# A mixture-of-experts kernel: one table entry per tile for the weights to prepare, and output rows stored one turn later

### What is the reference?

```python
expert_idx = np.argmax(logits, axis=1)
gate_w = probs[np.arange(N), expert_idx]
for e in range(E):                                  # E = 8
    mask = expert_idx == e
    h = np.maximum(x[mask] @ w1[e], 0.0)            # 512 -> 1024
    out[mask] = gate_w[mask, None] * (h @ w2[e])    # 1024 -> 512
...
g = x @ w_gate; silu = g * (1.0 / (1.0 + np.exp(-g))); val = x @ w_val
return (silu * val @ w_out).astype(np.float32)
```

### Which lines change?

Before, a turn of ScalarE or VectorE reads three table entries (new expert or not, the count that its waits use, the slot) ahead of the W2 pieces and three more ahead of the W1 pieces. After it, one entry holds the number of the expert where its weights are to be prepared, and 0 elsewhere; the slot is worked out inside the branch, and the semaphore on which VectorE waits starts higher by 8, so that the same number serves both waits. What a turn has read for W1 is kept for the W2 pieces of the next turn (`carry`), except where that next turn is the first of a loop's body, the first behind a loop, or under a branch. The store of a turn's output rows moves from the turn's end to the next turn, behind the activation of x (`x_high`) and ahead of the weight pieces. What the final call does for the last tiles is widened by one store.

```diff
         def expert_tiles(eng, step, finish):
 
             for t in range(4):
-                step(t, t, 0, t, unit_of(t - 2))
+                step(t, t, 0, t, unit_of(t - 2), t >= 2)
             with eng.Fori(1, 6, 1) as m:
                 t = eng.snap(m * 4)
                 h = eng.snap(m * 2)
                 for r in range(4):
                     step(t + r, r, t, r,
-                         Unit("w", t + (r - 2), h + (r // 2 - 1), r % 2, h + (r // 2 - 2), r % 2))
+                         Unit("w", t + (r - 2), h + (r // 2 - 1), r % 2, h + (r // 2 - 2), r % 2), r > 0)
             for t in range(24, 32):
-                step(t, t % 4, t - t % 4, t % 4, unit_of(t - 2))
+                step(t, t % 4, t - t % 4, t % 4, unit_of(t - 2), t > 24)
             used = tiles_used(eng)
             with eng.Fori(NT // 4, MT // 4, 1) as m:
                 t = eng.snap(m * 4)
...
 
         def next_weights(eng, t):
 
-
-            return (eng.value_load(tile_tab[0:1, 2, bass.ds(t, 1)], min_val=0, max_val=1),
-                    eng.value_load(tile_tab[0:1, 0, bass.ds(t, 1)], min_val=0, max_val=E - 2),
-                    eng.value_load(tile_tab[0:1, 3, bass.ds(t, 1)], min_val=0, max_val=1))
-
-        def half_split(eng, todo, part, a):
-
-            new, between, other = todo
-            with eng.If(new == 1):
+            return eng.value_load(tile_tab[0:1, 2, bass.ds(t, 1)], min_val=0, max_val=E - 2)
+
+        def half_split(eng, first, part, a):
+
+            with eng.If(first > 0):
+                other = eng.snap((first + 1) % 2)
                 for c in range(HC):
-                    part(other, between, c, a)
+                    part(other, first, c, a)
 
         def fixed(v, n):
 
...
             fill(zeros[:, :], 0.0)
             fill(cinc[:, 0:1], 0.0)
             pool.sem_inc(w2_low, HC)
+            for a in range(2):
+                pool.sem_inc(part_high[a], HC)
             pool.wait_ge(consts, 8)
             pool.affine_select(out=ident[:, :], in_=ident[:, :], compare_op=ALU.not_equal, fill=1.0, base=0,
                                pattern=[[-1, P]], channel_multiplier=1).then_inc(consts, 1)
...
                 act.dma_start(ys_v[:, bass.ds(t - 1, 1), :].rearrange("p t c -> p (t c)"),
                               yrow[:, par, :]).then_inc(ys_s[par], 16)
 
-            def high_part(slot, between, c, a):
-
-                act.wait_ge(raw_s[a][c], between * 16 + 16)
+            def high_part(slot, first, c, a):
+
+                act.wait_ge(raw_s[a][c], first * 16)
                 act.activation(w_hi[:, bass.ds(slot, 1), c, a, :].rearrange("p s f -> p (s f)"),
                                raw(c)[:, DM * a:DM * a + DM], ACT.Copy).then_inc(part_high[a], 1)
 
-            def tile(t, r, t0, k, now=None):
+            def tile(t, r, t0, k, now=None, carry=False):
                 first = fixed(t, 0)
                 if first:
                     x_high(0, 0)
-                if not (first or fixed(t, 1)):
-                    todo = next_weights(act, t - 1)
                 x_high(t + 1, r + 1)
                 if not (first or fixed(t, 1)):
-                    half_split(act, todo, high_part, 1)
+                    store_rows(t - 1, r % 2)
+                    half_split(act, weights_of[0] if carry else next_weights(act, t - 1), high_part, 1)
                 if not first:
-                    todo = next_weights(act, t)
-                    half_split(act, todo, high_part, 0)
+                    weights_of[0] = next_weights(act, t)
+                    half_split(act, weights_of[0], high_part, 0)
                 act.wait_ge(l1_ps, t + 1)
                 for n in range(2):
                     if not first:
...
                         act.wait_ge(l2_ps, t)
                     act.activation(hid_hi[:, 4 * n:4 * n + 4, :].rearrange("p k s -> p (k s)"),
                                    bank[2 + n][:, :], ACT.Copy).then_inc(mh_hi, 1)
-                if not first:
-                    store_rows(t, (r + 1) % 2)
 
             def pre_high(u):
 
...
                     act.wait_ge(pre_in[u.par], u.h * 32 + 32)
                     act.activation(pre_h[:, :, :], pre[u.par][:, :, :], ACT.Copy).then_inc(pre_hi, 1)
 
-            expert_tiles(act, tile, store_rows)
+            def finish(t, par):
+                store_rows(t - 1, 1 - par)
+                store_rows(t, par)
+
+            weights_of = [None]
+            expert_tiles(act, tile, finish)
 
 
             def turned_copy(pr, k, bk):
...
                                c == 0 and h_ is hid_hi and w_ is w_hi, c == HC - 1 and h_ is hid_lo)
                 m.then_inc(l2_ps, 1)
 
-            def tile(t, r, t0, k, now=None):
+            def tile(t, r, t0, k, now=None, carry=False):
                 first = fixed(t, 0)
                 slot = pe.value_load(tile_tab[0:1, 1, bass.ds(t, 1)], min_val=0, max_val=1)
                 expert = pe.value_load(tile_tab[0:1, 4, bass.ds(t, 1)], min_val=0, max_val=E - 1)
...
             did(dve.tensor_tensor(te["new"][:, 1:MT], te["f"][:, 1:MT], te["f"][:, 0:MT - 1], ALU.subtract))
             did(dve.tensor_copy(tile_tab[:, 4, 0:MT], te["f"][:, 0:MT]), False)
             did(dve.tensor_scalar(tile_tab[:, 1, 0:MT], te_i[:, 0:MT], 1, None, ALU.bitwise_and), False)
-            did(dve.tensor_scalar(tile_tab[:, 3, 0:MT], te_i[:, 0:MT], 1, 1, ALU.bitwise_and, ALU.bitwise_xor), False)
-
-            did(dve.scalar_tensor_tensor(tile_tab[:, 2, 1:MT], te["f"][:, 1:MT], float(E - 1), te["new"][:, 1:MT],
-                                         ALU.is_lt, ALU.mult), False)
-            did(dve.tensor_scalar(tile_tab[:, 0, 0:MT], te["f"][:, 0:MT], 1.0, -1.0, ALU.max, ALU.add), False)
+            did(dve.scalar_tensor_tensor(te["new"][:, 1:MT], te["f"][:, 1:MT], float(E - 1), te["new"][:, 1:MT],
+                                         ALU.is_lt, ALU.mult))
+            did(dve.tensor_tensor(tile_tab[:, 2, 1:MT], te["new"][:, 1:MT], te["f"][:, 1:MT], ALU.mult), False)
 
             did(dve.tensor_scalar(tile_tab[:, 0, 47:48], e8["cum"][0:1, E - 1:E], -float(NT), None, ALU.add))
             did(dve.tensor_scalar(tile_tab[:, 0, 46:47], tile_tab[:, 0, 47:48], 1, 1, ALU.bitwise_and,
...
                 dve.wait_ge(l2_ps, t)
                 dve.tensor_copy(yrow[:, par, :], bank[6 + par][:, :]).then_inc(my_sb, 1)
 
-            def low_part(slot, between, c, a):
-
-                dve.wait_ge(part_high[a], between * HC + (c + 1))
+            def low_part(slot, first, c, a):
+
+                dve.wait_ge(part_high[a], first * HC + (c + 1))
                 dve.tensor_tensor(w_lo[:, bass.ds(slot, 1), c, a, :].rearrange("p s f -> p (s f)"),
                                   raw(c)[:, DM * a:DM * a + DM],
                                   w_hi[:, bass.ds(slot, 1), c, a, :].rearrange("p s f -> p (s f)").bitcast(F32),
...
                 dve.tensor_tensor(w_lo[:, 1, c, a, :], w_raw[:, 1, c, a, :], w_hi[:, 1, c, a, :].bitcast(F32),
                                   ALU.subtract).then_inc((w_low, w2_low)[a], 1)
 
-            def tile(t, r, t0, k, now=None):
+            def tile(t, r, t0, k, now=None, carry=False):
                 first = fixed(t, 0)
                 if first:
                     x_low(0, 0)
-                if not (first or fixed(t, 1)):
-                    todo = next_weights(dve, t - 1)
                 x_low(t + 1, r + 1)
                 if first or fixed(t, 1):
                     for c in range(HC):
                         expert1_low(c, t)
                 else:
-                    half_split(dve, todo, low_part, 1)
+                    half_split(dve, weights_of[0] if carry else next_weights(dve, t - 1), low_part, 1)
                 if not first:
-                    todo = next_weights(dve, t)
-                    half_split(dve, todo, low_part, 0)
+                    weights_of[0] = next_weights(dve, t)
+                    half_split(dve, weights_of[0], low_part, 0)
                 if now:
                     pre_sums(now)
                     pre_low(now)
...
                 b = pre[u.par][:, s0:s0 + n, :]
                 dve.tensor_tensor(b.bitcast(F32R), b, pre_h[:, 0:n, :].bitcast(F32), ALU.subtract).then_inc(pre_lo, 1)
 
+            weights_of = [None]
             expert_tiles(dve, tile, copy_rows)
 
 
```

More of the change, by code:

```diff
@@ L64, in build @@
     QT = (0, 9, 18, 26, NT)
-    RT_OH, RT_POS, RT_ROW, RT_TABS, RT_SHIFT, RT_DONE = 5, 20, 31, 40, 45, 48
+    RT_OH, RT_POS, RT_ROW, RT_TABS, RT_SHIFT, RT_DONE = 5, 20, 31, 39, 44, 47
     assert (B, NI, KD, NP, NG, NT) == (8, 4, 4, 4, 2, 34) and F1 == CW and F2 == 12 * P and E == 8
```

### What did one profiled run look like?

One profiled execution on the slowest core, in us unless ns is written; L12 is line 12 of the kernel. 1 busy time (PEld: TensorE's weight loads), 2 busy tenths in 40 slices (PEclk: granted clock), 3 DMA queues, 4 the chain that ended last, 5 costly groups with the idle time before them and its releaser, 6 DMA issues.

```text
span 1512.8 us, 26025 instructions
## 1 busy us (share of the span) xinstructions
PE 1450.2 (96%) x8094; PEld 1304.6 (86%) x8095; DVE 735.8 (49%) x1330; ACT 532.7 (35%) x935; POOL 246.9 (16%) x317
## 2 busy tenths in 40 slices
PE   8999999999879999996999999999999999999998
PEld 8888878887767787786998899899989988998996
DVE  3777743335464544423554455445535544553452
ACT  5554422334353343422323322332233223323322
POOL 3333323332323222104002100210120010000000
PEclk9999899999989999998999999999999999999999
DMA  5663654446484656324575475757466754756584
GB/s 112 160 174 98 222 185 162 142 141 207 161 277 163 221 196 220 110 82 140 202 292 211 174 259 192 285 170 289 175 229 222 299 198 160 261 203 257 216 320 139
DMA packets 112258, 299.78 MB, mean 198 GB/s; under 512 B 44680, under 2 KB 56456, under 8 KB 102928
## 3 DMA queue, kind: packets, MB, share of 16 engines
q1 hardware_dynamic: 92224, 232.04, 43.8%
q0 software_dynamic: 14592, 56.64, 10.9%
q10 hardware_dynamic: 5328, 9.70, 1.8%
HBM read 240.66 MB, written 57.67 MB: 197 GB/s over the span
## 4 chain that ended last, share of the span: by engine, by line
PE 77%; DVE 5%; ACT 5%; issue 5%; ACTq 4%; DVEq 2%; POOL 1%; DMA 1%; POOLq 0%
PE banks L1015 40%; PE banks L1317 32%; ACT w_hi L881 2%; PE banks L1233 1%; ACTq L359 1%; ACTq L360 1%; ACTq L358 1%; PE banks L1296 1%; DVE w_lo L1612 1%; ACT pre_h L920 1%; DMA wst<-wsp 1%; PE banks L1222 1%; DVE yrow L1607 1%; DVEq L358 1%; DVEq L359 1%
## 5 line engine op out<-in xcount | busy, mean ns | idle before, releaser
L1317 PE MATMUL banks<-xo_hi,wst 128*128 128x384 f32 (+1 forms) x2016 | 490.0, 327 | 5.1 <-DVE xo_lo L1684 4.3
L1317 PEld LDWEIGHTS banks<-xo_hi,wst 128*128 128x128 f32 x2016 | 357.7, 189 | 6.2 <-issue 4.5
L1317 PE MATMUL banks<-xo_lo,wst 128*128 128x384 f32 (+1 forms) x1008 | 328.8, 326 | 0.0
L1015 PE MATMUL banks<-ost,ht_hi 128*128 128x512 f32 x816 | 252.6, 391 | 0.0
L1317 PEld LDWEIGHTS banks<-xo_lo,wst 128*128 128x128 f32 x1008 | 190.2, 189 | 0.2
L1015 PEld LDWEIGHTS banks<-ost,ht_hi 128*128 128x128 f32 x816 | 152.0, 188 | 30.6
L1015 PE MATMUL banks<-ost,ht_lo 128*128 128x512 f32 x408 | 159.0, 390 | 0.0
L1690 DVE TENSOR_TENSOR ht_lo<-hall,ht_hi 128x768 fp32r<-128x768 f32 (+1 forms) x72 | 65.9, 915 | 142.9 <-ACT ht_hi L966 142.7
L723 POOL DMA_INDIRECT yg<-ys,pos_i x29 | 36.7, 1266 | 567.3 <-PE banks L1296 489.7
L1015 PE MATMUL banks<-w_hi,hid_hi 128*128 (+1 forms) x296 | 115.2, 389 | 1.0 <-issue 1.0
L966 ACT ACTIVATE ht_hi<-hall 128x768 fp32r<-128x768 f32 (+1 forms) x72 | 58.2, 808 | 164.1 <-PE banks L1015 164.1
(11 more groups left out here) (215 smaller groups left out, 2135.0 us busy)
## 6 DMA issues: line engine op xcount, KB each, us to landing
wst<-wsp SPq DMA_DIRECT2D x72, 1792.0 KB, 7.4
ost<-osp SPq DMA_DIRECT2D x72, 512.0 KB, 5.5
raw_a<-in_moe_w SPq DMA_DIRECT2D x48, 256.0 KB, 3.9
raw_b<-in_moe_w SPq DMA_DIRECT2D x48, 256.0 KB, 4.8
wsp<-pre_h POOLq DMA_DIRECT2D x24, 448.0 KB
wsp<-pre POOLq DMA_DIRECT2D x24, 448.0 KB, 3.8
ys<-yrow ACTq DMA_DIRECT2D x37, 256.0 KB, 3.6
x_in<-in_x SPq DMA_DIRECT2D x32, 256.0 KB, 4.4
```

Of the source, the lines that this page charges most:

```text
L1015: return pe.matmul(o, lhs, rhs, start=start, stop=stop)
L1317: m = pe.matmul(bank[s0 + to][:, 0:n], wst[c % 3][:, kt, h, wop, :], x_[:, xop_, kt, 0:n], start=start and kt == 0 and h == 0 and x_ is xo_hi,
```

### How fast was the old version?

| what | value |
|---|---|
| time, median of 3 runs | 1512.52 us (1511.92 to 1515.26) |
| profiled execution: its own time, its span | 1514.37 us, 1512.8 us |
| TensorE busy, matmuls | 1450.2 us (96%), 8094 |
| VectorE, ScalarE, GpSimd busy | 735.8 (49%), 532.7 (35%), 246.9 us (16%) |
| mean granted TensorE clock | 0.986 |
| read from the table at L358, ScalarE | 71 times, median 286 ns each |
| read from the table at L358, VectorE | 71 times, median 306 ns each |
| share of the chain that ended last: PE; ScalarE's and VectorE's sequencers | 77%; 4% and 2% |

### Faster or slower?

The edit saved 2.3% of the run time.

| | before | with the change |
|---|---|---|
| time, median | 1512.22 us (4 runs) | 1478.67 us (4 runs, 1478.52 to 1479.79) |
| ratio, 95% interval | | 0.9774, 0.9762 to 0.9786 |
| span of the profiled execution | 1512.8 us | 1477.1 us |
| last product of the expert stage ends, first filler behind it starts | 681.69 us | 647.62 us |
| TensorE's waits for relu from 200 us to the end of that stage | 26.0 us in 12 turns | 0.9 us in 1 turn |

The account below looks back on a forecast made before the run. The prediction took TensorE to bound the expert stage. Removing 23 us of waits for relu and 4 us of lost clock gave -27 us, so 1485 us, range 1477 to 1496.

Parts of the forecast that it names:

- Where TensorE waits: Expert stage: all TensorE waits the change can affect are the hidden rows' turning waiting for relu, 26.0 us in 12 turns.
- How much earlier relu comes: ScalarE after the store: 1.2 us allowed for read and branches instead of 5.2 us, so relu starts 3.5 to 4 us earlier.
- The turn with sixteen pieces: Expert-stage turn with the longest wait: keeps 3 us of 6.5 us, so 23 of 26 us of waits are removed.
- The clock: TensorE at 400 to 500 us: up to 7 us of full clock lost, partly behind the waits; 4 us counted as gain.
- VectorE's fewer reads: VectorE beside TensorE in the expert stage: it gets the same reads back, and its waits stay hidden.
- The other side: Store's wait for VectorE's copy delays weight pieces and relu: 1 us more in each of 12 turns, 1525 us; slower 0.02.

### Why was the prediction right, and what it sized wrong?

**Main cause.** In 12 turns of the expert stage TensorE stood still because ScalarE's relu came late. Ten of them were turns with weight pieces: ScalarE first waited for VectorE's copy of the output rows and stored them, then read the table with nothing queued (six reads ahead of the pieces in an expert's first turn, three in its second), and only then rounded the eight or sixteen pieces that stand ahead of relu. With the change one read or none stands there in most of these turns, and x is split ahead of the store. These waits fell from 26.0 us to 0.9 us, and TensorE's busy time for the same products from 455.0 to 446.1 us, since its clock no longer fell behind the waits. That makes 34.0 of the 34.1 us by which the stage became shorter. It is shown by experiments, not only by the traces. With six unused reads put ahead of the weight pieces, in the turns with pieces alone, the waits were back at 27.0 us, the clock at 0.98, and the time at 1514.45 us, as before the change (1512.2). With the fewer reads alone, the store left at the end of the turn, the kernel took 1478.68 us, the whole gain.

**Where TensorE waits.** The prediction said that all waits worth having were those for relu, 26.0 us in 12 turns. This was right. It took them all for waits of turns with weight pieces; two of them, 1.02 us at 386.7 us and 0.86 us at 519.3 us, were in turns without pieces, each right behind a turn with pieces. They went too.

**How much earlier relu comes.** It allowed 1.2 us from the store's end to the first piece where 5.2 us passed, and took relu as 3.5 to 4 us earlier, enough for each turn with eight pieces. Measured were 1.42 us instead of 5.24 in an expert's first turn (3.8 us less) and 0.34 us instead of 3.40 in a second one (3.1 us less). All waits in turns with eight pieces are gone.

**The turn with sixteen pieces.** It was to keep 3 us of its 6.45 and kept 0.91: 5.5 us went where the prediction took off 3.5. The prediction looked at this turn alone. In the kernel before its store and its first piece were these:

```profile
420.75 0.34 ACTq L875 DMA_DIRECT2D ys<-yrow  x1
...
424.49 2.18 ACT L881 ACTIVATE w_hi<-raw_a 128x512 f32 x4
```

From the store's end to the first piece 3.40 us passed, and 0.34 us with the change, as its W2 pieces go by the entry read a turn earlier. That is 3.1 us. The other 2.6 us come from the turn ahead of it, which has pieces too: behind TensorE's last turning of hidden rows (414.48 us before, 406.01 us with the change) the store was issued after 6.27 us before and after 3.65 us with the change. VectorE, which has to finish its low parts before it comes to the copy of the rows, was done with them 1.3 us behind that turning before (415.74 us) and 1.4 us ahead of it with the change (404.65 us). So a late turn made the next one late, and the change took the lateness of both away. In sum 25.1 us of waits went, and 23 were forecast.

**The clock.** This is the term that was too small: 4 us forecast, 8.9 us measured. The prediction took it from one stretch of 100 us and counted about half of what the clock lacked there. Over the whole stage before (200 to 682 us) the mean granted clock was 0.98, which over 482 us is about 10 us; with the change it was 1.00. In 12 us slices of the kernel before, all those with a clock below 1.00 hold or follow one of four waits, of 6.45, 2.62, 2.62 and 2.38 us. Around the longest it looks like this (columns: stretch, PE, PEld, DVE, ACT, POOL busy, clock, DMA share, GB/s):

```profile
426.00:438.00 12.00, 5.55 (x25) 4.69 (x24) 10.01 (x19) 8.63 (x17) 0.28 (x1) 0.72 0.88 289
438.00:450.00 12.00, 9.38 (x43) 7.44 (x41) 7.58 (x12) 6.50 (x14) 3.79 (x6) 1.00 0.77 267
450.00:462.00 12.00, 12.00 (x52) 10.36 (x53) 5.44 (x11) 2.92 (x5) 3.17 (x6) 0.86 0.71 250
```

The third slice has no idle time and still only 52 matmuls, where slices at full clock have 60 or 61: its clock is 0.86, behind a wait of 2.62 us that ended at its start. The timeline of the kernel before shows the same in the eight transposes behind a wait:

```profile
414.48 1.14 PE L1233 MATMUL banks<-ident,hid 128*128 128x128 f32 x8 [3.03 <-ACT hid L900]
...
433.44 1.97 PE L1233 MATMUL banks<-ident,hid 128*128 128x128 f32 x8 [6.45 <-ACT hid L900]
...
449.96 1.84 PE L1233 MATMUL banks<-ident,hid 128*128 128x128 f32 x8 [2.62 <-ACT hid L900]
```

1.97 us is the lower of the two clock levels, 1.2 GHz, and 1.14 us the upper one, 2.4 GHz. A wait of 2.62 us was followed by the low level and one of 3.03 us was not, so not each wait costs clock. The Trainium skill, "TensorE: Matmul & The Clock Gate", section "What's actually happening", says that the array's clock goes to 1.2 GHz when it has been idle and to 2.4 GHz when it is busy. This case's traces agree (0.72 in the slice of the 6.45 us wait, 1.00 in all slices of the twelve stall-free turns ahead of 354 us).

**VectorE.** The prediction said that VectorE's fewer reads would stay hidden. With VectorE reading six times a turn as before and ScalarE as changed, the time was 1481.5 us, 2.8 us above the change with overlapping intervals and 1.2 us more wait for relu. So VectorE's reads are nearly hidden; whether the rest is real is open.

**The other side.** The store's wait for VectorE's copy, now ahead of the weight pieces and relu, was named as the way to lose. It cost nothing, because the same copy had been waited for at the turn's end, ahead of the same pieces and the same relu: with the store put back and the single read kept the kernel took 1478.7 us, with the store moved and all reads kept 1483.4 us. The prediction reckoned the two parts as one sum, and did not see that either alone comes within 5 us of the whole gain. With the clock 4.9 us and the waits 2.1 us above their terms, the stage won 7.0 us more than the 27 us of the forecast, and the whole kernel 6.5 us more.

### What carries over to other kernels?

Read the slack of the engine that serves the bottleneck in the turns with the most work, not on average: here the 4.6 us (2.9 and 1.7) in which ScalarE mostly read the table cost TensorE nothing in most of the 37 turns, and 34 us through 12 of them. Where one such turn follows another, the lateness adds up, and so does what a change takes off. When two small changes shorten the same late path, each can win nearly the whole gain alone, so expect no sum from them. Add to the removed waits of TensorE the busy time that its lower clock took behind them, read over the whole stage: here 9 us on 25.

### What did the runs show of the hardware?

- A table read by ScalarE's sequencer costs its time when ScalarE has nothing queued, and almost nothing when it has: six reads ahead of the pieces put 5.15 us between the store's end and the first piece (1.42 without them), five reads behind eight pieces left relu 4.19 us behind the first piece, as without them. Where eight more pieces followed the five reads, 1.25 us of idle time arose. The Trainium skill, "Perfetto Trace Analysis", section "Sequencer Loop", has the sequencer push an engine's instructions into a queue and execute control instructions itself. The two runs agree with it.
- A read is recorded with a median of 286 ns on ScalarE. Six in a row, each with its range check, put 3.7 us more ahead of the pieces (5.15 - 1.42), about 0.6 us for each.
- TensorE's waits, 0.8 to 6.5 us long, took a further third of their sum in clock: 8.9 us with the 25.1 us that went, and 9.2 us with the 26.1 us that an experiment brought back. Only four of the twelve waits had a lower clock with or behind them.
